# Bonus added in PSUM with channels first, and the gate and slot scores taken from y instead of from turned x

### What is the reference?

```python
for t in range(S):                      # B, H, S, D = 4, 8, 768, 48
    cur = np.einsum('bhd,bhe->bhde', u[None] * kt, vt)
    y[:, :, t] = np.einsum('bhd,bhde->bhe', rt, state + cur)
    state = wt[:, :, :, None] * state + np.einsum('bhd,bhe->bhde', kt, vt)
x = attn_out.transpose(0, 2, 1, 3).reshape(B * S, H * D)

# first mixture: one expert of 8 for each token with x @ w_skip > 0
do_compute = x @ w_skip > 0
logits = x[do_compute] @ w_gate         # 384 x 8
e_idx = np.argmax(logits, axis=1)
x[do_compute] += gate_w * (relu(x @ w1[e]) @ w2[e])

# second mixture: 32 slots over all tokens
logits = x @ phi                        # 384 x 32
slot_input = softmax(logits, over tokens).T @ x
out = softmax(logits, over slots) @ slot_out
```

### What does the change do?

- The bonus is now a product with a 64-wide block of u, so that each of the 48 rows of a head holds the bonus of the token (channels first, 768 columns in two PSUM banks). VectorE multiplies it by v, now also loaded with channels first (`vc`), straight into the PSUM columns of y; the products of y accumulate onto it.
- y is copied to a buffer that keeps the four pairs of a batch. The gate, skip and phi scores of a batch are computed from these copies (weights packed by pair on the host), four pairs accumulated. They are copied to `raw_scores`; the gate scores are then turned, the phi scores are put back into PSUM with one product with the identity.
- y is still turned for x, one pair later rather than two, into a bank of A; ScalarE copies it to x. The transposes of x and their copies are gone.
- A goes in two halves of three chunks through one pair of banks, not in three thirds through two pairs. GpSimd masks a whole pair in one instruction, after the second scan of the next pair.
- The y buffers, `vc` and the raw scores lie in the expert weight buffers, so w2 of the first expert and w1, w2 of the second load later.

```diff
+            def bonus_products(n):
+                pe.wait_ge(rk_ready, n + 1)
+                if n:
+                    pe.wait_ge(bonus_y_ready, n)
+                for t0, t1 in ((0, 4 * C), (4 * C, S)):
+                    for a in range(2):
+                        rows = slice(64 * a, 64 * a + 64)
+                        last = nc.tensor.matmul(bonus_cols[rows, t0:t1], u_sb[rows, n % QP, :], rk[rows, t0:t1],
+                                                start=True, stop=True, tile_position=(64 * a, 64 * a), skip_group_check=True)
                 last.then_inc(bonus_full, 1)
...
             def a_products(n, s):
-                g = 3 * n + s
-                if g >= 2:
-                    pe.wait_ge(a_copied, g - 1)
-                for c in (2 * s, 2 * s + 1):
+                if s == 0:
+                    pe.wait_ge(r_ready, n + 1)
+                    if n >= 2:
+                        pe.wait_ge(y_free, n - 1)
+                else:
+                    pe.wait_ge(a_copied, 2 * n + 1)
+                for c in range(3 * s, 3 * s + 3):
...
             def y_products(n):
+
+                pe.wait_ge(bonus_y_ready, n + 1)
                 pe.wait_ge(state_ready, n + 1)
-                if n:
-                    pe.wait_ge(y_free, n)
...
-                pe.wait_ge(a_masked, 3 * n + 3)
+                pe.wait_ge(a_masked, n + 1)
...
             def y_transposes(n):
                 pe.wait_ge(y_copied, n + 1)
+                pe.wait_ge(a_copied, 2 * min(n + 2, PAIRS))
                 for c in range(NC):
-                    last = nc.tensor.transpose(y_cols[:, c * C:(c + 1) * C], y_ch[:, c * C:(c + 1) * C], ident[:, :])
+                    last = nc.tensor.transpose(y_rows[:, c * C:(c + 1) * C], y_ch[:, n % QP, c * C:(c + 1) * C], ident[:, :])
                 last.then_inc(y_turned, 1)
 
+            def gate_scores(b):
+                pe.wait_ge(y_copied, QP * (b + 1))
+                pe.wait_ge(ktok_copied, 2 * min(QP * (b + 1) + 1, PAIRS))
...
+                for k in range(2):
+                    for j, (q, cells) in enumerate(score_cells(b)):
+                        for p in range(QP):
+                            for i in cells:
+                                c = BATCH * q + i - NC * b
+                                last = nc.tensor.matmul(ktok_bank[NS * i:NS * (i + 1), (2 * k + j) * P:(2 * k + j + 1) * P], gate_sb[:, k, p, :],
+                                                        y_ch[:, p, c * C:(c + 1) * C], start=(p == 0), stop=(p == QP - 1),
+                                                        tile_position=(0, NS * i), skip_group_check=True)
+                last.then_inc(scores_full, 1)
...
             for n in range(PAIRS):
-                k_transposes(n)
-                pe.wait_ge(r_ready, n + 1)
-                a_products(n, 0)
-                pe.wait_ge(rk_ready, n + 1)
-                bonus_rows(n)
-                a_products(n, 1)
-                a_products(n, 2)
-                if n >= 2:
-                    y_transposes(n - 2)
-                pe.wait_ge(ktok_copied, 2 * n + 1)
-                bonus_turned(n)
-                chunk_sums(n)
                 if n:
                     y_products(n - 1)
...
+                k_transposes(n)
+                a_products(n, 0)
+                bonus_products(n)
+                chunk_sums(n)
+                a_products(n, 1)
+                if n:
+                    y_transposes(n - 1)
+                if n and n % QP == 0:
+                    gate_scores(n // QP - 1)
             y_products(PAIRS - 1)
+            gate_scores(B - 1)
             y_transposes(PAIRS - 1)
+            gate_turned(0, 4, bank[7])
+            pe.wait_ge(scores_copied, B)
+            gate_turned(4, NB, bank[6])
...
             for n in range(PAIRS):
                 spread_mid_w(n)
-                if n >= 2:
-                    copy_y(n - 2)
+                if n:
+                    copy_y(n - 1)
                 copy_ktok(n)
                 copy_a(n, 0)
-                copy_bonus_rows(n)
                 copy_a(n, 1)
-                copy_a(n, 2)
-                copy_bonus(n)
-                weigh_v(n)
...
+                if n:
+                    x_out(n - 1)
+                if n and n % QP == 0:
+                    copy_scores(n // QP - 1)
...
+            def bonus_outputs(n):
+
+                dve.wait_ge(bonus_full, n + 1)
+                dve.wait_ge(ld_vc[n % 4], 16 * (n // 4 + 1))
+                if n:
+                    dve.wait_ge(y_copied, n)
+                V.tensor_tensor(y_cols, bonus_cols, vc_sb[:, n % 4, :], ALU.mult).then_inc(bonus_y_ready, 1)
...
             for n in range(1, PAIRS):
                 mid_up(n)
                 products(n)
-                if n >= 3:
-                    x_out(n - 3)
+                mid_down(n)
+                bonus_outputs(n - 1)
+                chain(n - 1)
                 k_input(n)
-                chain(n - 1)
                 r_inputs(n)
...
             for n in range(PAIRS):
-                for s in range(3):
-                    pool.wait_ge(a_copied, 3 * n + s + 1)
-                    x = a_sb[n % 2][:, :, 2 * s:2 * s + 2, :]
-                    nc.gpsimd.affine_select(out=x, in_=x, compare_op=ALU.is_gt, fill=0.0, base=0,
-                                            pattern=[[0, 2], [0, 2], [1, C]], channel_multiplier=-1).then_inc(a_masked, 1)
+                pool.wait_ge(a_copied, 2 * n + 2)
+                if n < PAIRS - 1:
+                    pool.wait_ge(mid_down_ready, n + 2)
+                x = a_sb[n % 2][:, :, :, :]
+                nc.gpsimd.affine_select(out=x, in_=x, compare_op=ALU.is_gt, fill=0.0, base=0,
+                                        pattern=[[0, 2], [0, NC], [1, C]], channel_multiplier=-1).then_inc(a_masked, 1)
```

More of the change, by code:

```diff
@@ L135, in build @@
         v_sb = [asb(f"v_sb{j}", [P, NC, 2, D]) for j in range(4)]
-        u_sb = asb("u_sb", [P, QP, 32])
+        u_sb = asb("u_sb", [P, QP, HALF])
+        gate_sb = asb("gate_sb", [P, 2, QP, NS])
         ones_at = asb("ones_at", [P, SCAN])
@@ L142, in build @@
         rk = work[:, 0:S]
-        spare = batch_t[:, :, :, :].rearrange("p k n t -> p (k n t)")
-        y_ch, bonus_ch = spare[:, 0:S], spare[:, S:S + 2 * C]
+        y_ch = w2_sb[0][:, :, :].rearrange("p k d -> p (k d)").rearrange("p (q t) -> p q t", t=S)
+        vc_sb = w2_sb[1][:, :, :].rearrange("p k d -> p (k d)").rearrange("p (j t) -> p j t", t=S)
+        raw_scores = w1_sb[1][:, :, :].rearrange("p k f -> p (k f)")[:, 0:2 * NT // BATCH * P].rearrange("p (k q t) -> p k q t", k=2, t=P)
         k_tok = asb("k_tok", [P, (NC - 1) * C])
         scores_t = [k_tok[:, j * P:(j + 1) * P] for j in range(2)]
-        bonus = asb("bonus", [P, 2 * P // 32, 2])
         a_sb = [asb(f"a_sb{j}", [P, 2, NC, C]) for j in range(2)]
@@ L230, in build @@
         y_free = sem("y_free")
+        ld_gates = sem("ld_gates")
+        ld_vc = [sem(f"ld_vc{j}") for j in range(4)]
+        bonus_full = sem("bonus_full")
+        bonus_y_ready = sem("bonus_y_ready")
+        scores_full = sem("scores_full")
+        scores_copied = sem("scores_copied")
         ident_own = sem("ident_own")
@@ L343, in build, with score_cells @@
         y_cols = y_bank[:, :, :].rearrange("p b t -> p (b t)")[:, 0:S]
-        def bonus_cols(g):
-            return a_bank[:, 2 * (g % 2), 2 * C:4 * C]
+        bonus_cols = a_bank[:, 2:4, :].rearrange("p b t -> p (b t)")[:, 0:S]
+        y_rows = a_bank[:, 0:2, :].rearrange("p b t -> p (b t)")[:, 0:S]
+        def score_cells(b):
+            first, last = b * NC, b * NC + NC - 1
+            return [(q, [n % BATCH for n in range(first, last + 1) if n // BATCH == q]) for q in range(first // BATCH, last // BATCH + 1)]
         def half_rows(t, h0, h1, backwards):
@@ L452, in _ @@
             sp.dma_start(by_partition(tokens)[:, NT:, :], zeros.unsqueeze(1).to_broadcast([P, LINE - NT, DM])).then_inc(cleared, 16)
-            for e in range(2):
-                load_w1(sp, e)
-                load_w2(sp, e)
+            load_w1(sp, 0)
             for b in range(B):
@@ L460, in _ @@
                              x_sb[:, b * NC:(b + 1) * NC, 0:DM]).then_inc(x_stored, 16)
+            sp.wait_ge(scores_full, B)
+            sp.wait_ge(y_turned, PAIRS)
+            load_w2(sp, 0)
+            sp.wait_ge(phi_full, 2)
+            load_w1(sp, 1)
+            sp.wait_ge(bonus_y_ready, PAIRS)
+            load_w2(sp, 1)
             sp.wait_ge(weight_ready, 1)
@@ L571, in a_products @@
                         rows = slice(64 * a, 64 * a + 64)
-                        last = nc.tensor.matmul(a_bank[:, 2 * (g % 2) + a, (c % 2) * C:(c % 2 + 1) * C], k_in[rows, cols], r_in[n % 3][rows, cols],
+                        last = nc.tensor.matmul(a_bank[:, a, (c % 3) * C:(c % 3 + 1) * C], k_in[rows, cols], r_in[n % 3][rows, cols],
```

(96 more changed lines are left out.)

142 lines of the change are left out of this document (25 added, 117 removed).

### Where does the old version spend its time?

The page is one execution under the profiler, slowest core; times in us unless marked ns, Lnnn a source line. Parts: engine busy times, 40 slices in busy tenths (PEclk is TensorE's granted clock), DMA queues, the critical chain, the costliest instruction groups (busy, mean ns, idle before and its releaser), DMA issues.

```text
span 383.6 us, 14805 instructions
## 1 busy us (share of the span) xinstructions
PE 352.2 (92%) x5876; PEld 270.8 (71%) x5876; DVE 281.6 (73%) x564; ACT 221.0 (58%) x681; POOL 113.6 (30%) x179
## 2 busy tenths in 40 slices
PE   7699999998999999989999999999999999599990
PEld 7477777777777888665777777777777778247360
DVE  7999999999999644695676777777776777250371
ACT  3777888787888764234555656565555566211060
POOL 3433322333222350155123333222223332561000
PEclk9899999999999999989999999999999999899995
DMA  8987655677558996013085699495949669789548
GB/s 307 412 299 283 248 202 206 247 261 266 206 198 238 418 418 263 7 22 113 21 329 206 220 338 379 171 372 170 388 161 350 227 239 406 260 278 345 211 157 336
DMA packets 31300, 97.58 MB, mean 254 GB/s; under 512 B 4062, under 2 KB 14410, under 8 KB 29722
## 3 DMA queue, kind: packets, MB, share of 16 engines
q1 hardware_dynamic: 29466, 93.81, 65.9%
q0 software_dynamic: 1792, 3.17, 2.6%
HBM read 85.53 MB, written 11.45 MB: 253 GB/s over the span
## 4 chain that ended last, share of the span: by engine, by line
PE 55%; DVE 8%; another core or an unknown queue 1%; issue 1%; ACT 1%; DVEq 0%; ACTq 0%
PE a_bank L772 19%; PE y_bank L781 18%; PE y_bank L926 3%; PE a_bank L942 3%; PE a_bank L637 2%; PE a_bank L705 2%; DVE x_all L1548 2%; PE a_bank L832 1%; PE y_bank L598 1%; PE y_bank L593 1%; PE ktok_bank L645 1%; PE sums_bank L645 1%; PE y_bank L605 1%; DVE batch_t L1355 1%
## 5 line engine op out<-in xcount | busy, mean ns | idle before, releaser
L781 PE MATMUL y_bank<-w_sb,work 128*32 128x192 f32 x1664 | 78.6, 326 | 0.6 <-ACT work L1129 0.5
L772 PE MATMUL a_bank<-w_sb,work 128*32 128x256 f32 x1248 | 77.9, 382 | 0.4 <-ACT work L1102 0.3
L781 PEld LDWEIGHTS y_bank<-w_sb,work 128*32 128x32 f32 x1664 | 64.9, 110 | 8.9 <-DVE work L1394 1.2
L1584 POOL TENSOR_SCALAR_AFFINE_SELECT a_sb<-a_sb 128x512 f32<-128x512 f32 x48 | 42.7, 902 | 87.8 <-ACT a_sb L1014 87.8
L772 PEld LDWEIGHTS a_bank<-w_sb,work 128*32 128x32 f32 x1248 | 42.5, 109 | 25.8 <-issue 12.9
L1102 ACT ACTIVATE work<-work 32x96 f32<-32x96 f32 x108 | 30.4, 281 | 39.9 <-PE a_bank L772 37.6
L1024 ACT ACTIVATE bonus_v<-v_sb,bonus 128x48 f32<-128x48 f32 x192 | 45.0, 321 | 14.0 <-DVE x_all L1258 13.9
L1438 DVE TENSOR_TENSOR ys<-work 32x192 f32<-32x192 f32 x104 | 37.0, 356 | 9.9 <-ACT work L1129 9.1
L1394 DVE STREAM_TRANSPOSE work<-hid 128x256 f32<-128x256 f32 x53 | 23.6, 445 | 26.2 <-PE y_bank L781 22.8
L572 PE MATMUL a_bank<-r_in,k_in 64*128 64x128 f32 x384 | 30.8, 294 | 0.0
L572 PEld LDWEIGHTS a_bank<-r_in,k_in 64*128 64x128 f32 x384 | 24.6, 192 | 6.3 <-issue 5.3
(11 more groups left out here) (314 smaller groups left out, 583.1 us busy)
## 6 DMA issues: line engine op xcount, KB each, us to landing
w_sb<-in_moe_w SPq DMA_DIRECT2D x20, 1536.0 KB, 11.8
wrk_sb<-in_wrk SPq DMA_DIRECT2D x16, 768.0 KB, 7.0
e_sb<-in_moe_w SPq DMA_DIRECT2D x8, 1536.0 KB, 11.3
wrk_sb<-in_wrk SPq DMA_DIRECT2D x15, 780.0 KB
v_sb<-in_vt SPq DMA_DIRECT2D x16, 288.0 KB, 2.9
tokens<-x_all SPq DMA_DIRECT2D x4, 1152.0 KB, 20.7
out<-x_all SPq DMA_DIRECT2D x12, 384.0 KB, 3.9
x_all<-in_moe_w SPq DMA_DIRECT2D x2, 1536.0 KB
```

The costliest lines, as they stand in the source:

```text
L772: last = nc.tensor.matmul(out[SUB * g:SUB * (g + 1), 0:FB], x[:, kk, :], w1_sb[j][:, kk, FB * g:FB * (g + 1)], start=(kk == 0), stop=(kk = ...
L781: last = nc.tensor.matmul(bank[4][SUB * g:SUB * (g + 1), 0:YW], h_t[:, SUB * k:SUB * (k + 1)], w2_sb[j][:, k, d:d + YW], start=(b == 0), s ...
L1584: nc.gpsimd.affine_select(out=x, in_=x, compare_op=ALU.is_gt, fill=0.0, base=0, pattern=[[0, 2], [0, 2], [1, C]], channel_multiplier=-1).t ...
```

### What were the times without the change?

| what | value |
|---|---|
| time, median of 3 runs | 390.28 us (386.94 to 390.55) |
| the profiled execution's own time | 385.3 us |
| its span | 383.6 us |
| busy: PE / DVE / ACT / POOL | 352.2 / 281.6 / 221.0 / 113.6 us |
| mean DMA rate | 254 GB/s |
| attention loop, to the last product of VectorE | to 131 us |
| from there to the second copy of the gate logits | to 157 us |
| sorting and the first gather, up to the first expert product | to 175 us |

### What happened to the run time?

Slower: a run takes 5.4% more time than it did.

The changed kernel takes 409.78 us (median of 10 runs, 405.44 to 412.38) against 386.76 us for the kernel before (10 runs): ratio 1.0537, 95% interval 1.0479 to 1.0595. It is slower, and outside the range forecast.

The account below looks back on a forecast made before the run. VectorE was taken to bound the kernel up to 131 us, then TensorE to the second logit copy. The terms 3 + 4 + 1 - 15 = -7 us gave 383 us, between 375 and 391.

Parts of the forecast that it names:

- What bounds the kernel before: VectorE sets the end up to 131 us, 8.09 us a pair; TensorE from 130.19 to 157.19 us.
- The bonus product and TensorE's round: In the loop, TensorE loses the bonus turns, gets scores, waits for A's copy; its round becomes about as long as VectorE's.
- The scores: On TensorE, 48 products a batch, twice the 24 at 0.86 us: 1.7 us, three times inside the loop.
- The term for all stalls in the loop together with the loads at the start: TensorE's scores and its wait for A's copy in the loop, plus extra loads of v at the start: +4 us.
- VectorE's price: In the loop, a 0.72 us addition becomes a 0.93 us product: +0.2 us a pair, 3 us in all.
- Behind the loop: From the last r times k to the logits, transposes of x go: 12 us in place of 27, 15 less.
- The loads: The second pair of first expert weights loads while the first rows are gathered: +1 us.
- The other side: TensorE's chain limits at 9.3 us a pair, 16 pairs at +1.2 us, about 395 us; 0.12 for slower.

Follow-up runs that it names:

- kernel with three edits: Second half of A ahead of the chunk sums, mask in two halves and late loads, all made to the changed kernel: 395.5 us, ratio 1.0221 to the kernel before.

### Why was the prediction wrong?

The forecast was 383 us (375 to 391), 7 us off the 390.28 us of the first three executions, with a chance of 0.12 for slower; measured were 409.78 us against 386.76, the median of ten.

**Main cause.** The limit of the loop over the pairs passed from VectorE, at 8.10 us a pair, to TensorE, at 9.15 us a pair and 12.77 us in the three rounds with scores: 15 x 1.05 + 3 x 3.62 = 26.6 us, where the last r times k came 26.75 us later. The change took work off ScalarE (221.0 to 175.9 us busy), which had time to spare, and put it into TensorE's chain. Three edits show it. Splitting the mask gave VectorE 0.7 us a pair back and left the rounds and the time alone (408.63 us). Exchanging two steps of TensorE, so that ScalarE's copy of A (the products inside a chunk) runs under the chunk sums, cut TensorE's wait for that copy from 1.0 to 0.3 us, the rounds from 9.15 to 8.43-8.84 us and the time to 400.11 us. Leaving out the phi scores cut the rounds with scores from 12.77 to 11.02 us. VectorE was close behind: its own round had grown to 9.23 us, and it caught up only in the rounds with scores. The exchange also took GpSimd's mask off VectorE's longest product, so what TensorE's relief alone is worth beside a VectorE at 9.23 us was not run.

**What bounds the kernel before.** Right: VectorE sets its rounds of 8.10 us, and TensorE sets the 27 us behind the loop (busy 26.70 of them). What was missing was the margin. TensorE's pieces in one old round sum to 7.52 us (8.10 less the 0.58 us for which each round waited for VectorE), only 0.6 us under VectorE. The new ones sum to 8.18 us and the new wait adds 0.98, which gives 9.15.

**The bonus product and TensorE's round.** The forecast let TensorE lose the bonus turns, gave the new product no price, and said that the round becomes "about as long as VectorE's". This step failed: VectorE's round was forecast at 8.3 us (8.09 + 0.2), and TensorE's became 9.15 us. The new product takes 1.44 us, where the old one and its turn took 0.78. A written f32 product runs as two records, and each column costs about 0.94 ns in each: 2 x 768 x 0.94 ns. The old product was 32 columns wide and worked on up to four chunks of 128 steps at once, in four tiles of the array (0.56 us for all six); the new one is 64 wide a head and takes the 768 steps one after the other. A block-diagonal u with one product for both heads took 1.48 us, so both packings cost the same. The wait for the copy of A was named in the forecast and measured 1.0 us a pair, all of it on the path, since TensorE had become the limit.

**The scores.** The forecast took 48 products as twice the 24 of 0.86 us. The 24 were records and the 48 were written products, which are 96 records: 3.62 us and not 1.7, off by a factor of two. At the old rate (0.79 us for 24 records, to the start of the next step) 96 records would take 3.2 us. The rest is that the old ones went in groups of four tiles, while half of the new groups fill two tiles and take the same 0.22 us: 16 groups are 3.5 us. The term for all stalls in the loop together with the loads at the start was 4 us, less than three times its own 1.7 us, and the forecast gives no reason why any of them should be hidden; the scores alone cost 3 x 3.62 = 10.9 us.

**VectorE's price.** The product of the bonus by v was put at 0.93 us and took 0.94. The +3 us for it never showed, because VectorE was no longer the limit. The forecast also left out that the mask, in its new place, slows the r product from 0.93 to 2.31 us. That was 1.4 us a pair; with the product it made VectorE's round 9.23 us, and TensorE's rounds, with those of the scores, just hid it.

**Behind the loop.** A gain was forecast and came, of 10.3 us in place of 15. Of the missing 5 us the scores are about 2 us (3.69 in place of 1.7). The rest is read from the timeline and was not isolated: a copy of A, its mask and the 1.0 us wait stand ahead of the last y product, and the last y product started 7.6 us behind the last r times k, and 9.1 us more were needed to the logits.

**The loads.** The mechanism was right, the size was too small: 1 us forecast. The two weight loads of 1.5 MB each were issued 2.5 and 3 us ahead of the first gather of rows, whose way to its use took 8.0 us in place of 4.9. With the two loads put behind the gathers it was back at 4.9 us, and the kernel took 404.8 us. Behind the late gather the first 48 expert products ran at a granted clock of about 0.53, 4.29 in place of 2.80 us; that was back too, but it was also absent in two kernels whose gather was late.

**The other side.** The strongest way to slower had been named: TensorE's chain as the limit, at 9.3 us a pair. The round measured was 9.15 us. It was given a total of 395 us because it kept the 15 us gain whole and had no long rounds with scores, and it was given too small a chance: TensorE's pieces of one old round could have been summed from the trace of the kernel before, and they left only 0.6 us of room.

**What remains open.** With the wait, the mask and the loads mended together the kernel still takes 395.5 us, 2.2% above the kernel before (1.4% to 3.0%). Its rounds of 8.43 and 12.05 us account for 15.8 of the 21.1 us by which its loop ends later; about 5 us lie in the first two rounds, behind a load, a mask and a fallen clock, and were not taken apart. No run took the longer bonus product or all of the scores out of the loop, and no run filled the half-filled groups of the scores.

### What carries over to other kernels?

Before moving work to an engine that is "not the bottleneck", sum its own pieces over one round, in order, and compare with the round: here the margin was 0.6 us and the change added 0.66 us of work and a 1.0 us wait. Count the same thing on both sides when a price is scaled: records of the trace are not products in the source, and for f32 there were two records for each. Count groups of tiles and not products alone: a group of two took as long as a group of four. When two steps of an in-order engine are independent, put the one whose result has to be copied first, so that the copy runs under the other; that exchange, which also moved the mask to a cheaper place, was worth 7.3 us of the trace here.

### What did the runs show of the hardware?

- GpSimd's mask and VectorE's instructions with two SBUF inputs, products and scans, ran in effect one after the other in these traces: the one that started first paid nothing. The r product takes 0.95 us alone, 1.62 us beside a half mask and 2.31 us beside a whole one; it started 0.1 us behind the mask (94.59 to 95.49 us with the mask in halves, 145.38 to 146.97 us in the changed kernel) and ended 0.82 us after it. Below, from the kernel with three edits, is a scan that started behind a half mask and took 2.42 us in place of 1.78, and a half mask that started during a scan and took 1.72 us in place of 0.87:

```profile
11.98 0.87 POOL L1525 TENSOR_SCALAR_AFFINE_SELECT a_sb<-a_sb 128x768 f32<-128x768 f32 x1 [7.33 <-ACT a_sb L984]
12.07 2.42 DVE L1167 TENSOR_TENSOR_SCAN decay<-wrk_sb,ones_at 128x780 f32<-128x780 f32 x1 [1.14 <-DMA wrk_sb<-in_wrk]
...
33.60 1.78 DVE L1180 TENSOR_TENSOR_SCAN decay<-wrk_sb,inv_at 128x780 f32<-128x780 f32 x1
34.32 1.72 POOL L1525 TENSOR_SCALAR_AFFINE_SELECT a_sb<-a_sb 128x768 f32<-128x768 f32 x1 [5.26 <-ACT a_sb L984]
```

The product of the bonus, which reads one of its inputs from PSUM, took 0.94 to 0.97 us with a mask beside it or without. The Trainium skill says that GpSimd's SBUF interfaces are shared with VectorE, with contention for instructions with two SBUF inputs (GPSIMD Engine Reference, Specifications). The traces agree, and show the size and who pays.

- The granted clock fell to the 1.2 GHz level (0.50) in three places, and only in one of them in every run. Around 16 to 20 us the kernel before and five of the six edited kernels show it (0.50 to 0.70 as the mean of the stretch); the changed kernel's profiled run and the one with one bonus product do not. TensorE's first round was 9.15 and 9.20 us in the two without it, 10.06 to 11.93 us in the five edited ones with it. While the tokens are sorted it falls in all of them, behind a stretch in which TensorE had little to do (in the changed kernel busy 0.77 of the 2 us from 175 us on, and none of the 2 us from 179). Windows of the changed kernel (busy time of PE, PEld, DVE, ACT, POOL, then clock, DMA share, GB/s):

```profile
178.00:181.00 3.00, 0.61 (x24) 0.34 (x15) 2.72 (x11) 0.60 (x1) 2.30 (x9) 0.69 0.99 421
...
196.00:199.00 3.00, 3.00 (x36) 1.84 (x32) 0.45 (x1) 0.38 (x1) 1.09 (x1) 0.53 0.64 172
```

The third place is at the first expert products, behind the idle time in which the late gather was awaited. There the clock fell in three of the five kernels with a late gather (TensorE idle for 2.58 to 3.54 us before; 4.29 to 4.48 us for the 48 products) and not in the other two (idle for 2.08 and 2.33 us; 2.80 us), nor in the two with late loads. So the late transfer cost 3.1 us as a wait and, in some executions, up to 1.7 us more in the clock.
